# Dealing ScalarE's copies over the tiles of an attention stage

## The diff under test

ScalarE's copies move. The late queries of the next pair are copied one head in tile 3 and one in tile 4 (both in tile 3 while pair 5 runs); the block means of the next pair one head in tile 5 and one in tile 0 of the pair that uses them, each with a signal of its own. In the pairs 5 and 6 ScalarE copies the turned odd tiles, in pair 7 all of them; these were VectorE's. The block maxima are taken in two parts, behind tiles 1 and 2. VectorE's reciprocal of the sums stands between the two masks of a tile. TensorE turns the next pair's keys and queries behind the values instead of ahead of them, and its scores wait for the last queries only at tile 2.

```diff
--- before.py
+++ after.py
@@ -387,6 +387,12 @@
         BEHIND = {(PAIRS - 1, t): ST + t - 4 for t in (ST - 2, ST - 1)}
         THIRD, BESIDE = ST // 2, P + 4
 
+        def turned_by_act(i, t):
+            return isinstance(i, int) and (i == PAIRS - 1 or HP < i and t % 2 == 1)
+
+        def early_queries(i):
+            return isinstance(i, int) and i == HP + 1
+
         def gate_bank(n):
             return Q_BANK if n == NT - 2 else T_BANK[0] if n == NT - 1 else G_BANK
 
@@ -604,7 +610,7 @@
                 if first:
                     pool.wait_ge(vsum_ok, 1)
                 else:
-                    pool.wait_ge(vmean_ok, i - 1)
+                    pool.wait_ge(vmean_ok, 2 * i - 2)
                 pool.sem_inc(waited, 1)
                 n = BLOCK * D // 2
                 for step in range(4):
@@ -728,7 +734,7 @@
 
             act.activation(neg_max[:, 0:1], kT[:, 0:1], ACT.Exp).then_inc(warm, 1)
 
-            def stage(i, par, piece):
+            def stage(i, par, piece, heads=(0, 1)):
 
                 act.wait_ge(qk_ps, 3 * i + piece + 1)
                 if piece == 0:
@@ -737,20 +743,28 @@
                 lo, n, at = (0, 256, 256) if piece == 1 else (256, 512, 0)
                 if piece == 1:
                     act.activation(kT[:, PRE + 512:PRE + S], Q_BANK[:, 0:256], ACT.Copy)
-                for hh in range(2):
+                for hh in heads:
                     r = slice(D * hh, D * hh + D)
                     queries = Q_BANK[r, at:at + n].rearrange("p (u q) -> p u q", q=HQ)
                     last = act.activation(qT[r, par, lo // HQ:(lo + n) // HQ, hh, :], queries, ACT.Copy, scale=-SCALE)
-                last.then_inc(qk_sb, 1)
+                if heads[-1] == 1:
+                    last.then_inc(qk_sb, 1)
 
             def block_mean_rows(i, par, hh):
 
-                if hh == 0:
-                    act.wait_ge(vsum_ok, i + 1)
+                act.wait_ge(vsum_ok, i + 1)
+                if hh:
+                    act.wait_ge(v_cleared, 2)
                 v_sum = block_sum[SUMS * hh:SUMS * hh + NB, par, :].rearrange("p (a n) -> p a n", a=1).broadcast_to([NB, UNITS, D])
-                last = act.activation(vW[0:NB, par, :, hh, 0:D], v_sum, ACT.Copy, scale=1.0 / BLOCK)
-                if hh == 1:
-                    last.then_inc(vmean_ok, 1)
+                act.activation(vW[0:NB, par, :, hh, 0:D], v_sum, ACT.Copy, scale=1.0 / BLOCK).then_inc(vmean_ok, 1)
+
+            def probs_out(i, t):
+
+                u = ST * i + t
+                act.wait_ge(pT_sb, u + TWO)
+                act.wait_ge(pT_ps, u + 1 + THREE)
+                act.wait_ge(av_ps, u + SIX - 1)
+                act.activation(pT[0:KG, t % 2].rearrange("p a h q -> p (a h q)"), T_BANK[t % 2][0:KG, 0:2 * P], ACT.Copy).then_inc(pT_sb, 1)
 
             def attend(i, par, last_pair):
                 for t in range(ST):
@@ -764,10 +778,18 @@
                                               bias=neg_max[:, slot + a:slot + a + 1])
                     last.then_inc(probs_ok, 1)
 
-                    if 1 <= t < 4 and not last_pair:
+                    if t == 0:
+                        block_mean_rows(i, par, 1)
+                    if turned_by_act(i, t):
+                        probs_out(i, t)
+                    if t in (1, 2) and not last_pair:
                         stage(i + 1, 1 - par, t - 1)
-                    if t >= ST - 2 and not last_pair:
-                        block_mean_rows(i + 1, 1 - par, t - ST + 2)
+                    elif t == 3 and not last_pair:
+                        stage(i + 1, 1 - par, 2, (0, 1) if early_queries(i) else (0,))
+                    elif t == 4 and not last_pair and not early_queries(i):
+                        stage(i + 1, 1 - par, 2, (1,))
+                    elif t == ST - 1 and not last_pair:
+                        block_mean_rows(i + 1, 1 - par, 0)
                     if isinstance(i, int):
                         if (i, t) in GATE_COPY:
                             gate_rows(GATE_COPY[i, t])
@@ -1027,28 +1049,36 @@
                               (hlo_ok, 2), (w1_lo_ok, 2 * DC), (w2_lo_ok, 2 * DC), (w1_in, 16 * DC), (w2_in, 16 * DC), (xs_in, 16 * (ROUND - 2)), (y_sb, 1), (y_free, 1), (o_sb, GT), (glo_ok, TWO), (e_used, 1)):
                 dve.sem_inc(signal, n)
 
-            def block_max(i, par):
-
-                dve.wait_ge(qk_sb, 3 * i + 2)
-                dve.wait_ge(ksum_ok, i + 1)
-                dve.tensor_reduce(k_max, kT[:, PRE:PRE + S].rearrange("p (n j) -> p n j", j=BLOCK), axis=AX.X, op=ALU.max).then_inc(kmax_ok, 1)
-
-            def mask_scores(i, par, t):
+            def block_max(i, part):
+
+                lo, hi = (0, 512) if part == 0 else (512, S)
+                if part == 0:
+                    dve.wait_ge(ksum_ok, i + 1)
+                dve.wait_ge(qk_sb, 3 * i + part + 1)
+                last = dve.tensor_reduce(k_max[:, lo // BLOCK:hi // BLOCK], kT[:, PRE + lo:PRE + hi].rearrange("p (n j) -> p n j", j=BLOCK), axis=AX.X, op=ALU.max)
+                if part == 1:
+                    last.then_inc(kmax_ok, 1)
+
+            def mask_scores(i, par, t, units=(0, 1)):
 
                 u = ST * i + t
                 slot = 12 * par + 2 * t
-                dve.wait_ge(s_ps, u + 1)
-                dve.wait_ge(probs_ok, u + 1)
-                dve.sem_inc(waited, 1)
-                for a in range(2):
+                if units[0] == 0:
+                    dve.wait_ge(s_ps, u + 1)
+                    dve.wait_ge(probs_ok, u + 1)
+                    dve.sem_inc(waited, 1)
+                for a in units:
                     var_ = 0 if (t, a) == (0, 0) else 2 if (t, a) == (ST - 1, 1) else 1
                     last = dve.tensor_tensor_reduce(out=masked[:, t % 3, a, :], in0=S_BANK[t % 2][:, KW * a:KW * a + KW], in1=mask[:, var_, :],
                                                     scale=1.0, scalar=3.0e38, op0=ALU.add, op1=ALU.min, accum_out=neg_max[:, slot + a:slot + a + 1])
-                last.then_inc(masked_ok, 1)
+                if units[-1] == 1:
+                    last.then_inc(masked_ok, 1)
 
             def probs_out(i, t):
 
                 u = ST * i + t
+                if turned_by_act(i, t - 1):
+                    dve.wait_ge(pT_sb, u + TWO)
                 dve.wait_ge(pT_ps, u + 1 + THREE)
                 dve.wait_ge(av_ps, u + SIX - 1)
                 dve.tensor_copy(pT[0:KG, t % 2].rearrange("p a h q -> p (a h q)"), T_BANK[t % 2][0:KG, 0:2 * P]).then_inc(pT_sb, 1)
@@ -1066,7 +1096,6 @@
             def normalise(i, par, t, dst):
                 u = ST * i + t
                 slot = 12 * par + 2 * t
-                invert_sums(i, par, t)
                 dve.wait_ge(rinv_ok, u + 1)
                 dve.tensor_tensor(dst, outputs_at(t)[:, :, 0:D],
                                   rinv[:, slot:slot + 2].rearrange("p (h a) -> p h a", a=1).broadcast_to([P, 2, D]), ALU.mult).then_inc(att_out, 1)
@@ -1453,24 +1482,31 @@
                     return x_all[:, bass.ds(at, P)].rearrange("p (h d) -> p h d", h=2)
 
                 for t in range(ST):
-                    probs_out(i, t)
+                    if not turned_by_act(i, t):
+                        probs_out(i, t)
                     if isinstance(i, int):
                         after_probs(i, t)
-                    if t + 2 < ST:
-                        mask_scores(i, par, t + 2)
-                    elif not last_pair:
-                        mask_scores(i + 1, 1 - par, t + 2 - ST)
+                    more = t + 2 < ST or not last_pair
+                    coming = (i, par, t + 2) if t + 2 < ST else (i + 1, 1 - par, t + 2 - ST)
+                    if more:
+                        mask_scores(*coming, (0,))
+                    if t:
+                        invert_sums(i, par, t - 1)
+                    if more:
+                        mask_scores(*coming, (1,))
                     if isinstance(i, int):
                         after_masks(i, t)
                     if t:
                         normalise(i, par, t - 1, out_at(t - 1))
                     if isinstance(i, int):
                         after_outputs(i, t)
-                    if t == 2 and not last_pair:
-                        block_max(i + 1, 1 - par)
+                    if t in (1, 2) and not last_pair:
+                        block_max(i + 1, t - 1)
+                invert_sums(i, par, ST - 1)
                 normalise(i, par, ST - 1, out_at(ST - 1))
 
             block_max(0, 0)
+            block_max(0, 1)
             dve.wait_ge(consts_in, 16)
             dve.wait_ge(warm, 1)
 
@@ -1481,10 +1517,8 @@
             dve.tensor_reduce(block_sum[:, 0], blocks[:, 0].rearrange("p (j d) -> p d j", d=D), axis=AX.X, op=ALU.add).then_inc(vsum_ok, 1)
             dve.wait_ge(vsum_ok, 1)
             dve.wait_ge(v_cleared, 2)
-            for hh in range(2):
```

(15 more changed lines are left out.)

## The computation

```python
B, H, S, D = 2, 8, 768, 64          # block = 32, window = 16
k_sum = k.reshape(B, H, nb, block, D).max(axis=3)
v_sum = v.reshape(B, H, nb, block, D).mean(axis=3)
scores_l = scale * q @ k.T           # kept where |i - j| < window
scores_s = scale * q @ k_sum.T + log(block)
a = softmax(concat(scores_l_masked, scores_s))
out = a @ concat(v, v_sum)
# then x = moe(out); y = fourier_mix_and_ffn(x)
```

## Where the time went without the edit

| | |
|---|---|
| time, median of 3 runs | 598.96 us (598.02 to 601.97) |
| profiled execution | 598.04 us, its span 595.8 us |
| TensorE busy | 565.5 us, 95% |
| VectorE busy | 333.2 us, 56% |
| ScalarE busy | 241.9 us, 41% |
| GpSimd busy | 122.5 us, 21% |
| exponentials (L763) | 96, mean 386 ns, two to a tile |

### Profiler output for the unedited kernel

The page is one execution under the profiler, slowest core; times in us unless marked ns, Lnnn a source line. Parts: engine busy times, 40 slices in busy tenths (PEclk is TensorE's granted clock), DMA queues, the critical chain, the costliest instruction groups (busy, mean ns, idle before and its releaser), DMA issues.

```text
span 595.8 us, 10243 instructions
## 1 busy us (share of the span) xinstructions
PE 565.5 (95%) x3096; PEld 465.1 (78%) x3097; DVE 333.2 (56%) x931; ACT 241.9 (41%) x456; POOL 122.5 (21%) x135
## 2 busy tenths in 40 slices
PE   3799998999988999999999999999999999999997
PEld 2677976878767888888658788888888888888886
DVE  3877689687852674623676755453534434533333
ACT  3578765654411462421327323334333333332331
POOL 5666645204700000100100412004100000200000
PEclk9999999889999999999999999999999999999999
DMA  7989744883564542831125500000100000100001
GB/s 157 187 157 202 154 92 128 315 341 147 202 218 179 177 169 87 303 120 35 42 100 212 213 1 0 1 0 1 71 2 0 2 0 1 72 0 1 0 1 70
DMA packets 62103, 61.98 MB, mean 104 GB/s; under 512 B 45488, under 2 KB 45744, under 8 KB 61040
## 3 DMA queue, kind: packets, MB, share of 16 engines
q1 hardware_dynamic: 57184, 47.52, 28.0%
q0 software_dynamic: 3440, 11.32, 5.0%
q10 hardware_dynamic: 1440, 2.64, 1.4%
HBM read 48.58 MB, written 12.89 MB: 103 GB/s over the span
## 4 chain that ended last, share of the span: by engine, by line
PE 86%; DVE 6%; DMA 3%; issue 2%; ACT 2%; DVEq 0%; ACTq 0%; SPq 0%; POOL 0%; POOLq 0%
PE bank L2194 22%; PE bank L2181 22%; PE bank L2012 11%; PE bank L1985 10%; PE bank L1846 3%; PE bank L1819 2%; PE bank L1871 2%; PE bank L1889 2%; PE bank L1855 2%; DMA x_all<-sorted_x 1%; PE bank L1997 1%; PE bank L1881 1%; PE bank L1973 1%; PE bank L2132 1%; PE bank L2088 1%
## 5 line engine op out<-in xcount | busy, mean ns | idle before, releaser
L2181 PE MATMUL bank<-parts 128*128 128x512 f32 x576 | 139.7, 391 | 0.4 <-DVE parts L1496 0.4
L2194 PE MATMUL bank<-parts 128*128 128x512 f32 x576 | 138.2, 389 | 0.0
L2194 PEld LDWEIGHTS bank<-parts 128*128 128x128 f32 x576 | 108.1, 188 | 22.5
L2181 PEld LDWEIGHTS bank<-parts 128*128 128x128 f32 x576 | 107.4, 188 | 22.8 <-issue 0.6
L1496 DVE TENSOR_TENSOR parts<-arena,parts 128x512 fp32r<-128x512 f32 (+1 forms) x108 | 78.1, 755 | 77.2 <-ACT parts L950 75.4
L2012 PE MATMUL bank<-parts 128*128 128x512 f32 x312 | 77.0, 398 | 1.4 <-DVE parts L1496 1.1
L1985 PE MATMUL bank<-parts 128*128 128x512 f32 x312 | 76.6, 401 | 1.1 <-DVE parts L1496 1.1
L1985 PEld LDWEIGHTS bank<-parts 128*128 128x128 f32 x312 | 58.7, 192 | 13.5 <-issue 1.6
L2012 PEld LDWEIGHTS bank<-parts 128*128 128x128 f32 x312 | 56.9, 188 | 13.1 <-DVE parts L1496 1.5
L950 ACT ACTIVATE parts<-arena 128x512 fp32r<-128x512 f32 x48 | 30.2, 630 | 83.2 <-PE bank L2194 83.2
L1496 DVE TENSOR_TENSOR parts<-bank,parts 128x512 fp32r<-128x512 f32 x52 | 35.2, 687 | 43.6 <-ACT parts L940 19.7
(11 more groups left out here) (247 smaller groups left out, 659.3 us busy)
## 6 DMA issues: line engine op xcount, KB each, us to landing
mid<-in_moe_w SPq DMA_DIRECT2D x16, 512.0 KB, 5.8
arena<-in_moe_w SPq DMA_DIRECT2D x16, 512.0 KB, 6.3
arena<-in_moe_w_ch SPq DMA_DIRECT2D x2, 2048.0 KB, 7.6
arena<-in_moe_w_ch SPq DMA_DIRECT2D x4, 1024.0 KB, 9.2
arena<-in_k SPq DMA_DIRECT2D x16, 192.0 KB, 3.3
arena<-in_q SPq DMA_DIRECT2D x16, 192.0 KB, 4.0
mid<-in_v SPq DMA_DIRECT2D x16, 192.0 KB
x_all<-folded_y SPq DMA_DIRECT2D x6, 512.0 KB, 6.5
```

What stands on the lines that cost most here:

```text
L2181: last = pe.matmul(bank[2 + f % 2][:, 0:GN], w[:, f % 2, r], x[:, par, c, :], start=(c == 0 and w is m1_hi and x is cT_hi), stop=(c == DC ...
L2194: last = pe.matmul(bank[4 + t][:, :], x[:, f % 2, r], w[:, f % 2, :], start=(f == 0 and x is g_hi and w is m2_hi), stop=(f == MC - 1 and w ...
```

## Timing with the edit

Slower: a run takes 1.1% more time than it did.

The changed kernel took 605.39 us (median of 5 runs, 602.2 to 608.43) against 598.96 us before (now 5 runs, with the same median and the same extremes): a ratio of 1.0112, 95% interval 1.0076 to 1.0149. It is slower by 1.1%, where 593.5 us was forecast. The profiled execution took 602.2 us with a span of 600.3 us, 4.5 us over the span before. It was the fastest of the five; the other four had lower mean granted clocks (0.986 to 0.975 against 0.988) and took 605.2 us and more. All ratios here leave disturbed executions out, medians do not, so the two can differ by a few tenths of a per cent.

The account below looks back on a forecast made before the run. Attention was taken as bound by TensorE (10.71 of 12 us), ScalarE close behind, and by VectorE in the last pairs (11.23 of 12). Gains of 3.5 and 2 us gave 599.0 - 5.5 = 593.5 us, range 588.5 to 598.5.

Parts of the forecast that it names:

- The attention stage is the only place touched: Whole kernel: the change touches only attention, about the first 115 us, so the 5.5 us gain was summed there.
- Evening out ScalarE's load: Attention loop: late queries and mean copies spread over tiles, about 0.7 us a pair, 3.5 us over four plain, three heavier pairs.
- the two waits: In a pair: TensorE idle 0.38 us before turning the queries, next pair's scores waiting 0.29 us; doubled for hidden idle time.
- The copies moved from VectorE to ScalarE: Last pairs: twelve 0.42 us copies leave VectorE, busy 11.23 of 12 us; 5 us of its time, 2 us on the path.
- The way to slower: Later pairs: ScalarE's added copies delay exponentials 0.4 us in each of twelve tiles, about 603 us; slower by over 1%, chance 0.06.

## Afterwards

### Why the prediction was wrong

The forecast was 593.5 us (588.5 to 598.5), faster by 5.5 us; measured were 605.39 us, slower by 1.1%.

The main cause lies outside what was forecast. The change adds 32 instructions, waits included, to ScalarE's program ahead of a row load in the experts' stage. That moves this untouched load to a place where ScalarE's instruction stream stops for 0.32 us in its middle. The DMA instruction behind the gap then took 5.31 us instead of 0.39, TensorE waited 5.1 us for the rows instead of 2.5, and the low clock after the wait cost 1.1 us more. It is shown from both sides. The old kernel with 32 idle instructions at a point where ScalarE was idle anyway took 1.0058 of its time (1.003 to 1.0085), with the same gap and an issue of 4.81 us. The changed kernel with 8 idle instructions more took 0.9992 of the old time (0.9961 to 1.0023), with the gap gone. Making the load 0.3 us late without moving it to that place cost nothing (1.0011, 0.9983 to 1.0039). Of the 11.9 us between forecast and measurement about 7 are this, estimated from 0.9992 of 598.96 us; the other 5 are forecast gains that did not come.

- *"The attention stage is the only place touched", so the sum was made there.* This is the step that failed. It was true of the work and not of the programs: what stands behind in an engine's program moves too. With the gap out of the way the change is neutral (0.9992), so the 1.1% slower belongs to this step.
- *Evening out ScalarE's load returns 0.7 us a pair, 3.5 us in all.* Right mechanism in the loop, at a somewhat smaller size: a pair went from 10.3 to 9.77 us, 0.5 us, and pair 4 began 2.4 us earlier. The working has a slip: the two waits, 0.38 and 0.29 us, make 0.7 us as they stand and 1.3 doubled, so the 0.7 is the undoubled sum, and the measured 0.5 us is below even that. It was not kept. Half a microsecond of lead was left at tile 3 of pair 4, where TensorE does its gate work: from tile 0 to there it is 9.25 us instead of 7.34. Three waits may share that. The transposes of the next pair now stand behind logits and values, and ScalarE waits for them and does its gate copy late; with the old order the same stretch took 8.74 us, against 9.15 to 9.96 in four executions with the new one. The queries' DMA had TensorE wait 0.96 us in that run. The reciprocal between the two masks waited 1.24 and 1.81 us for the values in tiles 2 and 3 of the changed kernel, but ScalarE, still at its copies there, began the next exponentials 1.1 us or more after the masks had ended. How the rest divides among them was not tried.
- *The copies moved from VectorE to ScalarE return 2 us, because VectorE is the limit in the last pairs.* Wrong in sign. VectorE was freed (11.23 to 9.21 us of 12 in pair 7), but a copy on ScalarE cannot start until TensorE has turned the tile whose exponentials ScalarE has just made, and the next exponentials stand behind it in order. With the copies put back on VectorE, pair 5 took 11.97 us instead of 13.17, and in the same clocks pairs 6 and 7 took 23.6 us instead of 24.5: the copies cost 2.1 us, 1.2 of it in pair 5. This, and not VectorE, is where the last half microsecond of lead went. The waits from 90 to 121 us agree (who waited for what, us in total, times, longest). TensorE's turn of a tile waited for the exponentials, in the old kernel

```profile
PE bank L1855 <- ACT arena L763: 1.0, 2, 0.6
```

and in the changed one

```profile
PE bank L1891 <- ACT arena L777: 2.6, 4, 0.9
```

and ScalarE stood idle ahead of its copies (L767), partly for that turn; "issue" is idle time for which the profile shows no releaser:

```profile
ACT arena L767 <- issue: 5.1, 5, 2.6
...
ACT arena L767 <- PE bank L1891: 1.9, 3, 0.7
```

- *The way to slower was ScalarE's copies delaying exponentials, 603 us.* The mechanism was there, with 2.1 us instead of the 4.8 us that 0.4 us in each of twelve tiles would be, but it was not what made the kernel slower: with what the loop gained attention as a whole ended 0.9 us late, and with the gap moved away this left a ratio of 0.9992.

Of the 4.5 us between the two profiled spans, 0.9 us is the later arrival at the row load, 2.6 us the longer wait, 1.1 us the low clock behind it (they are rounded). The low clock does not hang on the long wait alone: in the changed kernel with 8 idle instructions the same stretch took 8.8 us too, behind a wait of 1.95 us. The median lies 3 us above that profiled execution; the slower executions had lower mean clocks, 0.975 to 0.986 against 0.988, and where in them the clock was low no trace shows.

Why the stream stops just there is settled in part. Where the gap lay inside the load, a packet of 8 KB on a queue of the kind "instruction" began 4.0 to 4.4 us after it in the three kernels with the weight loads under way, and 1.0 us after it with the load ahead of them; the issue of the load ended 1.54 to 1.58 us behind the start of the packet in all four. The Trainium skill, "Runtime: NRT & Kernel Launch", section "Instruction fetch mechanics", says that an engine's program is fetched in blocks of 16 KiB, 256 instructions, by a DMA queue of the sequencer's own, and calls the cost of crossing a block mostly hidden. The traces agree with such a fetch at a fixed place in the program, in packets of 8 KB here, but the cost was not hidden: 2.6 us of wait. That the DMA issue waits for this packet is read from four traces and was not tested.

### What to carry to other kernels

Adding or removing instructions on an engine shifts everything behind them in its program, and a time-critical DMA issue can fall on a bad place. Before a loss or a gain is put down to an edit, look in the chain for issue gaps and long DMA issues in stages that the edit did not touch, and run the edit once more with a handful of idle instructions added; if the time jumps, it was the place. Better still, issue a load that the bottleneck will wait for ahead of bulk loads instead of beside them: with that alone the changed kernel ran at 0.996 of the old time (0.9928 to 0.9993).

Moving a copy from a busy engine to a less busy one pays only if its input is ready where it stands in that engine's order. Here it put a round trip through TensorE between two groups of exponentials, 2.1 us lost in three pairs, although the totals of busy time looked better. To see it, compare the length of the same stretch and not its start time, which varied by 1.2 us between executions of the same code.

### What the runs showed of the hardware

- A plain DMA instruction on ScalarE (258 KB, usually 0.35 to 0.46 us to issue) took 4.81 to 5.31 us to issue in the three kernels in which the issue gap of 0.32 to 0.33 us lay inside its own preparation while another engine was issuing eight 512 KB loads, four of them out already. In four kernels without the gap it took 0.39 to 0.46 us with the same loads under way, issued 0.03 to 0.41 us behind the first of the last four, and in a fifth, 0.84 us behind it, 0.40 us.
- Issued ahead of those loads, with the gap of 0.32 us still in its preparation, the same instruction took 2.00 us, and nobody waited.
- In the four kernels with the gap inside this load (the three above and this one) its issue ended 1.54 to 1.58 us behind the start of the next 8 KB packet on the instruction queue. That packet came 4.0 to 4.4 us behind the start of the gap with the loads under way and 1.0 us without them.
- After waits of TensorE of 4.1 to 5.5 us there its granted clock from 170 to 190 us was 0.83 to 0.91, so part of the stretch at 1.2 instead of 2.4 GHz; with waits of 0 to 2.5 us it was 1.00 in five kernels and 0.91 in one.
